# Two-FFN kernel: the second FFN's first product by Strassen's seven half-size products

## The diff under test

Two steps f become a pair. Its 256 hidden rows, the 512 input rows and the 512 tokens are cut in halves, and the first product is made by seven products (2 pieces of 128 input rows x 3 parts = 6 matmuls of 256 tokens each) instead of eight. Between them stand pieces (3 matmuls of 512 columns) of the second product of the pair before. ScalarE keeps one product, VectorE makes seven adds of 128 x 256, and the sigmoid, the gate and the split then act on two 128 x 512 halves. The sums of weight blocks S1 to S4 are made by GpSimd and kept split, and take the room that w_out had: w_out is loaded again and split again for every tile, in a ring of four. The sums of x2 blocks T1 to T4 are made by GpSimd too. Buffers are laid over one another in one arena.

```diff
+HALF = 256
+A11, A12, S1, A22, S2, S3, S4 = range(7)
+B11, B21, B22, T2, T1, T3, T4 = range(7)
+PRODUCTS = ((A11, B11, 0), (S2, T2, 2), (S1, T1, 1), (S4, B22, 3), (A12, B21, 0), (S3, T3, 2), (A22, T4, 3))
+P_A11B11, P_S2T2, P_S1T1, P_S4B22, P_A12B21, P_S3T3, P_A22T4 = range(1, 8)
+USES = {t: 1 + [x[1] for x in PRODUCTS].index(t) for t in range(7)}
+PAIRS = NF // 2
+RING = 4
...
-        X2_LOADS = {0: (0, 1), 5: (2,), 8: (3,)}
-        X2_STEPS = {4: 0, 7: 1, 10: 2, 13: 3}
+        X2_STEPS = {5: B11, 6: B21, 7: B22, 9: T2, 10: T1, 11: T3, 12: T4}
+        X2_PAIRS = {4: B11, 5: B21, 6: B22, 7: T2}
+        ROWS_STEPS = {4 + 2 * p: p for p in range(6)}
+        W_OUT_STEPS = {12: 0, 13: 1}
+        ROWS_PAIRS = {1: 6, 3: 7}
...
+            def load_w_out2(k):
+                if k < 2:
+                    sp.wait_ge(result_stored, 16 * (M0 - 1))
+                elif k < 4:
+                    sp.wait_ge(g_ready, NF * M0)
+                else:
+                    sp.wait_ge(w_out2_ready, k - 1)
+                f = k % NF
+                sp.dma_start(w_out_raw(k), w_out2[f * P:(f + 1) * P, :]).then_inc(w_out2_loaded[k % 2], 16)
+            def load_rows(p):
+                if p == 0:
+                    sp.wait_ge(hid_ready, NF * (M0 - 1) + 1)
+                else:
+                    sp.wait_ge(rows_ready, p)
+                if p == PAIRS - 2:
+                    sp.wait_ge(hid_ready, NF * M0)
+                for e in range(2):
+                    to = rows_raw(p)[:, 2 * e * HALF:2 * (e + 1) * HALF]
+                    sp.dma_start(to.rearrange("p (t c) -> p t c", t=KT),
+                                 w_in2[:, (2 * p + e) * P:(2 * p + e + 1) * P].rearrange("(t p) c -> p t c", p=P)
+                                 ).then_inc(rows_loaded, 16)
...
+            def split_w_out2_lo(k):
+                hi, lo = ring(k)
+                pool.wait_ge(w_out2_hi_done, k + 1)
+                nc.gpsimd.tensor_tensor(lo, w_out_raw(k), hi.bitcast(F32), ALU.subtract).then_inc(w_out2_ready, 1)
+            def sum_rows(p):
+                def raw(a):
+                    return rows_raw(p)[:, a * HALF:(a + 1) * HALF]
+                pool.wait_ge(rows_loaded, 32 * (p + 1))
+                nc.gpsimd.tensor_tensor(raw(S3), raw(A11), raw(S1), ALU.subtract).then_inc(rows_summed, 1)
+                pool.wait_ge(rows_summed, 4 * p + 1)
+                nc.gpsimd.tensor_tensor(raw(S1), raw(S1), raw(A22), ALU.add).then_inc(rows_summed, 1)
+                pool.wait_ge(rows_summed, 4 * p + 2)
+                nc.gpsimd.tensor_tensor(raw(S2), raw(S1), raw(A11), ALU.subtract).then_inc(rows_summed, 1)
+                pool.wait_ge(rows_summed, 4 * p + 3)
+                nc.gpsimd.tensor_tensor(raw(S4), raw(A12), raw(S2), ALU.subtract).then_inc(rows_summed, 1)
+            def sum_x2(i):
+                pool.wait_ge(x2_ready, 7 * i + 1)
+                nc.gpsimd.tensor_tensor(raw_of(T1), raw_of(T3), raw_of(B11), ALU.subtract).then_inc(x2_summed, 1)
+                pool.wait_ge(x2_summed, 4 * i + 1)
+                nc.gpsimd.tensor_tensor(raw_of(T3), raw_of(B22), raw_of(T3), ALU.subtract).then_inc(x2_summed, 1)
+                pool.wait_ge(x2_ready, 7 * i + 3)
+                pool.wait_ge(x2_summed, 4 * i + 2)
+                nc.gpsimd.tensor_tensor(raw_of(T2), raw_of(B22), raw_of(T1), ALU.subtract).then_inc(x2_summed, 1)
+                pool.wait_ge(x2_summed, 4 * i + 3)
+                nc.gpsimd.tensor_tensor(raw_of(T4), raw_of(B21), raw_of(T2), ALU.subtract).then_inc(x2_summed, 1)
...
+                for c in range(KT):
+                    second_piece(mm, f, c)
+            def product(q, j):
+                rows, tokens, bank = PRODUCTS[j - 1]
+                i, r = divmod(q, PAIRS)
+                if j == P_A11B11:
+                    if q == 0:
+                        pe.wait_ge(gated_done, NF * M0 - 1)
+                    else:
+                        pe.wait_ge(c11_ready, q)
+                    if i == 0:
+                        pe.wait_ge(rows_ready, r + 1)
+                elif j == P_S2T2 and q:
+                    pe.wait_ge(u3_ready, q)
+                elif j == P_S1T1:
+                    if q == 0:
+                        pe.wait_ge(gated_done, NF * M0)
+                    else:
+                        pe.wait_ge(c22_ready, q)
+                elif j == P_S4B22 and q:
+                    pe.wait_ge(c21_ready, q)
+                elif j == P_A12B21:
+                    pe.wait_ge(a11b11_kept, q + 1)
+                elif j == P_S3T3:
+                    pe.wait_ge(u2_ready, q + 1)
+                elif j == P_A22T4:
+                    pe.wait_ge(c12_ready, q + 1)
+                if r == 0:
+                    pe.wait_ge(x2_ready, 7 * i + tokens + 1)
+                xh, xl = x2_parts(i, tokens)
+                wh, wl = rows_hi(r, rows), rows_lo(r, rows)
+                for k in range(2):
+                    for t, (w, x) in enumerate(((wh, xh), (wh, xl), (wl, xh))):
+                        last = nc.tensor.matmul(bank_of[bank][:, 0:HALF], w[:, k * P:(k + 1) * P], x[:, k, :],
+                                                start=(k + t == 0), stop=(k == 1 and t == 2))
+                last.then_inc(product_done, 1)
...
+            for q in range(PAIRS * M2):
+                mm, f = divmod(NF * M0 + 2 * q - 2, NF)
+                product(q, P_A11B11)
+                second_piece(mm, f, 0)
+                product(q, P_S2T2)
+                second_piece(mm, f, 1)
+                product(q, P_S1T1)
+                second_piece(mm, f, 2)
+                product(q, P_S4B22)
+                second_piece(mm, f, 3)
+                product(q, P_A12B21)
+                second_piece(mm, f + 1, 0)
+                product(q, P_S3T3)
+                second_piece(mm, f + 1, 1)
+                product(q, P_A22T4)
+                second_piece(mm, f + 1, 2)
+                second_piece(mm, f + 1, 3)
+            second_product(MT - 1, NF - 2)
+            second_product(MT - 1, NF - 1)
...
+            def split_w_out2_hi(k):
+                act.wait_ge(w_out2_loaded[k % 2], 16 * (k // 2 + 1))
+                act.wait_ge(g_used, NF * (M0 - 1) + 4 * k + 4 if k < RING else NF * M0 + k - RING + 1)
+                hi, _ = ring(k)
+                nc.scalar.activation(hi, w_out_raw(k), ACT.Copy).then_inc(w_out2_hi_done, 1)
+            def split_rows_hi(p):
+                act.wait_ge(rows_summed, 4 * p + 4)
+                act.wait_ge(g_used, NF * (M0 - 1) + 2 * p + 2)
+                for these in (slice(0, 4 * HALF), slice(4 * HALF, 7 * HALF)):
+                    nc.scalar.activation(weights[:, p, HIGH:REST][:, these], rows_raw(p)[:, these], ACT.Copy
+                                         ).then_inc(rows_hi_done, 1)
...
+            def keep_a11b11(q):
+                act.wait_ge(product_done, 7 * q + P_A11B11)
+                if q:
+                    act.wait_ge(c11_ready, q)
+                nc.scalar.activation(kept_a11b11, bank_of[0][:, 0:HALF], ACT.Copy).then_inc(a11b11_kept, 1)
+            def sigmoid_even(q):
+                act.wait_ge(c12_ready, q + 1)
+                act.wait_ge(c11_ready, q + 1)
+                if q:
+                    act.wait_ge(odd_gated, q)
+                nc.scalar.activation(nonlin2, h_even, ACT.Sigmoid, scale=1.702).then_inc(even_nonlin_done, 1)
+            def sigmoid_odd(q):
+                act.wait_ge(c22_ready, q + 1)
+                act.wait_ge(c21_ready, q + 1)
+                act.wait_ge(even_gated, q + 1)
+                nc.scalar.activation(nonlin2, h_odd, ACT.Sigmoid, scale=1.702).then_inc(odd_nonlin_done, 1)
+            def split_g2_hi(q, e):
+                act.wait_ge((even_gated, odd_gated)[e], q + 1)
+                act.wait_ge(g_used, NF * M0 + 2 * q + e - 1)
+                nc.scalar.activation(g_hi[:, e, :], (h_even, h_odd)[e], ACT.Copy).then_inc(g_hi_done, 1)
...
+            def split_rows_lo(p):
+                for h, these in enumerate((slice(0, 4 * HALF), slice(4 * HALF, 7 * HALF))):
+                    dve.wait_ge(rows_hi_done, 2 * p + h + 1)
+                    last = nc.vector.tensor_tensor(weights[:, p, LOW:HIGH][:, these], rows_raw(p)[:, these],
+                                                   weights[:, p, HIGH:REST][:, these].bitcast(F32), ALU.subtract)
+                last.then_inc(rows_ready, 1)
+            def split_x2_lo(i, t):
+                dve.wait_ge(x2_hi_done, 7 * i + t + 1)
+                hi, lo = x2_parts(i, t)
+                nc.vector.tensor_tensor(lo, raw_of(t), hi.bitcast(F32), ALU.subtract).then_inc(x2_ready, 1)
+            def add_u2(q):
+                dve.wait_ge(product_done, 7 * q + P_S2T2)
+                dve.wait_ge(a11b11_kept, q + 1)
+                nc.vector.tensor_tensor(u2, bank_of[2][:, 0:HALF], kept_a11b11, ALU.add).then_inc(u2_ready, 1)
+            def add_u4(q):
+                dve.wait_ge(product_done, 7 * q + P_S1T1)
```

(211 more changed lines are left out.)

332 lines of the change are left out of this document (154 added, 178 removed).

## The program it belongs to

```python
def _moe_ref(x, w_in, w_out, s, b):      # first FFN, 512 -> 2048 -> 512
    h = x @ w_in
    r = np.maximum(h, 0.0)
    g = s * (r * r) + b
    return (g @ w_out).astype(np.float32)

def _moe2_ref(x, w_in, w_out):           # second FFN, same sizes
    h = x @ w_in
    g = h * (1.0 / (1.0 + np.exp(-1.702 * h)))
    return (g @ w_out).astype(np.float32)
```

## Where the time went without the edit

| | us |
|---|---|
| median of 3 runs | 1219.49 (1218.57 to 1219.56) |
| profiled execution | 1218.93, its span 1216.9 |
| PE busy | 1204.0 (99%), 6360 matmuls |
| PE weight loads busy | 1050.5 (86%) |
| VectorE (DVE) busy | 607.1 (50%) |
| ScalarE (ACT) busy | 583.6 (48%) |
| GpSimd (POOL) busy | 213.9 (18%) |

### Profiler output for the unedited kernel

One profiled execution on the slowest core, in us unless ns is written; L12 is line 12 of the kernel. 1 busy time (PEld: TensorE's weight loads), 2 busy tenths in 40 slices (PEclk: granted clock), 3 DMA queues, 4 the chain that ended last, 5 costly groups with the idle time before them and its releaser, 6 DMA issues.

```text
span 1216.9 us, 18954 instructions
## 1 busy us (share of the span) xinstructions
PE 1204.0 (99%) x6360; PEld 1050.5 (86%) x6360; DVE 607.1 (50%) x1937; ACT 583.6 (48%) x1751; POOL 213.9 (18%) x244
## 2 busy tenths in 40 slices
PE   8999999999999999999999999999999999999998
PEld 5899999999888888888888888888888888888887
DVE  6788766777666666666434323322223322332222
ACT  6788666776666666666444522222222222222222
POOL 3765212222121212121035400000000000000000
PEclk9999999999999999999999999999999999999999
DMA  7753211311311212030133310100000100100000
GB/s 146 166 138 83 60 35 30 75 36 38 74 33 40 66 31 43 23 81 3 53 105 110 99 47 15 38 18 18 35 18 18 44 10 18 44 9 1 35 1 35
DMA packets 124389, 59.94 MB, mean 49 GB/s; under 512 B 94087, under 2 KB 114055, under 8 KB 124295
## 3 DMA queue, kind: packets, MB, share of 16 engines
q1 hardware_dynamic: 123072, 58.51, 19.3%
q10 hardware_dynamic: 1223, 0.23, 0.1%
HBM read 46.14 MB, written 12.58 MB: 48 GB/s over the span
## 4 chain that ended last, share of the span: by engine, by line
PE 93%; ACT 3%; DVE 2%; issue 1%; POOL 1%; DVEq 0%; POOLq 0%; ACTq 0%
PE psum L655 41%; PE psum L675 21%; PE psum L677 20%; PE psum L596 3%; PE psum L620 3%; PE psum L607 1%; PE psum L584 1%; PE psum L583 1%; ACT attn L775 1%; PE psum L518 1%; ACT qk_hi L762 1%; DVE qk_lo L981 0%; DVE g_lo L1052 0%; PE psum L545 0%; ACT g_hi L829 0%
## 5 line engine op out<-in xcount | busy, mean ns | idle before, releaser
L655 PE MATMUL psum<-x_hi,win_hi 128*128 128x512 f32 (+2 forms) x784 | 297.4, 379 | 0.2 <-DVE ffn L1041 0.2
L655 PE MATMUL psum<-x_lo,win_hi 128*128 128x512 f32 (+2 forms) x784 | 293.7, 375 | 0.0
L655 PE MATMUL psum<-x_hi,win_lo 128*128 128x512 f32 (+2 forms) x784 | 292.7, 373 | 0.0
L655 PEld LDWEIGHTS psum<-x_hi,win_lo 128*128 128x128 f32 x784 | 147.1, 188 | 19.9
L655 PEld LDWEIGHTS psum<-x_hi,win_hi 128*128 128x128 f32 x784 | 147.5, 188 | 19.5 <-DVE ffn L1041 0.4
L655 PEld LDWEIGHTS psum<-x_lo,win_hi 128*128 128x128 f32 x784 | 147.4, 188 | 18.7
L677 PE MATMUL psum<-g_lo,wout_hi 128*128 128x480 f32 (+1 forms) x448 | 163.4, 365 | 0.0
L677 PE MATMUL psum<-g_hi,wout_lo 128*128 128x480 f32 (+1 forms) x448 | 163.0, 364 | 0.0
L677 PE MATMUL psum<-g_hi,wout_hi 128*128 128x480 f32 (+1 forms) x448 | 162.1, 362 | 0.0
L827 ACT ACTIVATE g_hi<-ffn 128x512 fp32r<-128x512 f32 x96 | 60.7, 632 | 196.1 <-PE psum L675 194.5
L675 PE MATMUL psum<-wout_hi,g_hi 128*128 128x512 f32 x384 | 149.4, 389 | 0.0
(11 more groups left out here) (113 smaller groups left out, 1895.4 us busy)
## 6 DMA issues: line engine op xcount, KB each, us to landing
attn<-in_k_dram SPq DMA_DIRECT2D x31, 240.0 KB
attn<-in_v_dram SPq DMA_DIRECT2D x30, 240.0 KB
attn<-x_scratch SPq DMA_DIRECT2D x24, 256.0 KB, 2.7
attn<-in_q_dram SPq DMA_DIRECT2D x31, 192.0 KB
out_dram<-result SPq DMA_DIRECT2D x5, 1024.0 KB, 4.3
result<-in_moe_w_in_dram SPq DMA_DIRECT2D x16, 256.0 KB, 2.9
result<-in_moe_w_out_dram SPq DMA_DIRECT2D x16, 256.0 KB, 2.8
attn<-in_moe_w_in_dram SPq DMA_DIRECT2D x16, 256.0 KB, 3.0
```

What stands on the lines that cost most here:

```text
L655: last = nc.tensor.matmul(dst, w[:, f, kt, :], x, start=(kt + i == 0), stop=(kt == KT - 1 and i == 2))
```

## Forecast, written ahead of the run

The prediction took TensorE's instruction stream to set the second FFN's time: 1219.5 us, less 19 us for the shorter first product, plus 1.5 us of stalls, gives 1202 us, range 1197 to 1212.

## Measured

The kernel now needs 1.3% less time.

| | before | after |
|---|---|---|
| median, us | 1219.53 (1218.57 to 1220.91, 4 runs) | 1204.22 (1202.66 to 1205.87, 4 runs) |
| ratio | | 0.9874, 95% interval 0.9854 to 0.9894 |
| profiled execution, its span | 1218.93, 1216.9 | 1205.65, 1203.8 |
| matmuls | 6360 | 7224 |
| second FFN, first matmul to last matmul start | 686.12 to 1213.33 = 527.2 | 688.13 to 1200.16 = 512.0 |

The kernel became 15.3 us faster. Executions with a lower mean granted clock take longer: of the thirteen executions of the kernel before that stand beside the experiments, nine took 1218.0 to 1219.7 us and four, at a mean of 0.987 to 0.989, took 1227.7 to 1229.8 us (median of all thirteen 1219.26), and since the ratios of the experiments take such executions in, those results are read from medians and traces.

The account below looks back on a forecast made before the run.

Parts of the forecast that it names:

- A matmul of 256 columns costs 0.12 us: Second FFN, first product: 42 narrow matmuls a pair at 0.12 us, 5.04 us, priced from the nearest profile rows.
- The strongest way to be slower: Second FFN: full weight loads not hidden under 256 columns, 0.14 us a matmul, 5.88 us a pair, 1241 us; slower 0.10.
- 0.40 us saved per pair of steps: Second FFN, first product on TensorE: 5.44 us a pair becomes 5.04, saving 19 us over 48 pairs; second product unchanged.
- The stalls: Last tile of the first FFN: one row buffer's load, four GpSimd sums and split near 10.4 us; 1 to 2 us allowed.
- Work off the path: Second FFN, per pair of about 10.5 us: vector work 5.7 us, 6.5 with x2 splits and copies; ScalarE about 4.8 us.
- the tightest chain: Second FFN, each pair: product five, add, sigmoid, gate, split, ending about 1.3 us before TensorE wants it.

## Looking back

### Why the prediction was right

The forecast was 1202 us in a range of 1197 to 1212; the kernel took 1204.2 us, down from 1219.5.

**The main cause.** In the second FFN TensorE works without a gap but for 1.2 us, so the time is the length of its instruction stream, and the stream lost one eighth of the first product's columns. The experiments split this into two parts of opposite sign. Cutting the first product's matmuls in the old kernel from 512 to 256 columns, with nothing else changed, cost 17.0 us (1236.25 us against 1219.26). The new kernel with an eighth product put back took 1237.05 us, and with seven 1204.22 us: one product less brings 32.8 us (33.8 us in the traces of the second FFN, 545.8 against 512.0). The net is 15.8 us by the two medians, and 15.3 us were measured. The two kernels with eight products lie 0.8 us apart, so the loads, sums, adds and splits of the change, which only one of them has, cost next to nothing.

**A matmul of 256 columns costs 0.12 us.** The forecast took this from matmuls of the attention that start 0.12 us apart, though their weights have 96 columns; in the old kernel with halved matmuls it was 0.120 us with 128, and in the new kernel six took 0.71 us, 0.118 each. The strongest way to be slower, 0.14 us because full weight loads would not hide, did not come about. The records of weight loads (188 ns each) overlap one another and the matmuls, six of them within 0.89 us; their length is not their cost. The Trainium skill, "TensorE: Matmul & The Clock Gate", Back-to-back issue gap, gives columns at 2.4 GHz plus about 2.5 ns for an isolated gap. The traces of this case do not agree, and they decide: they show 13.3 ns on top of the columns, at 256 and at 512 alike, in streams where every matmul has a weight load of its own.

**The mis-sized term: 0.40 us saved per pair of steps.** It was 0.34 us (10.54 against 10.88), so 16.3 us over 48 pairs and not 19. The forecast took the second product, 24 wide matmuls a pair (512 columns), as unchanged at 0.227 us each. Right after narrow ones (256 columns) they start 0.233 and 0.236 us apart, and three take 0.70 us and not 0.68. The narrow ones came out a little cheaper (0.118 and not 0.120 us), which gives part of it back. A pair is 24 x 0.2267 + 42 x 0.120 = 10.48 us by the forecast's prices and 10.54 us in the trace, so the seven changes from narrow to wide and back cost 0.06 us net. That this is the width, not the alternation or the new traffic, three kernels show: with the two products of the old kernel in turns, all at one width, a pair stayed at 10.88 us; with narrow runs in the old kernel the first wide matmuls were at 0.233 and 0.236 us too; in the new kernel without the reloads of w_out three of them took 0.70 us as before, and a pair 10.54 us. What in TensorE makes them so stays open.

**The stalls: right in size, wrong in place, so the agreement is luck.** The forecast allowed 1.5 us in the last tile of the first FFN, where one buffer of weight rows goes round in about the time of two steps. That tile ran without a wait. The 1.2 us went in the second and third pair of the second FFN, where the split of a block of weight rows keeps VectorE for 3.08 us ahead of an add that TensorE needs. By itself that split takes 2.09 us; here it began beside a GpSimd operation. By estimate the longest wait, 0.46 us, would not have come about without the 0.99 us that this cost; no run tried it.

**Work off the path.** VectorE got 156 us more work and ScalarE 73 us, and the forecast said that the tightest chain would still end about 1.3 us before TensorE wants it. In a steady pair near 900 us the split of g ends at 908.94 + 0.68 = 909.62 us and TensorE uses it at 911.08: 1.5 us. From 740 to 1190 us VectorE is busy 6.1 us and ScalarE 4.4 us per pair, where the forecast had 6.5 and 4.8. The new kernel without 92 reloads and splits of w_out took 1203.7 us, no different from 1204.2, with 512.0 us in the second FFN like the kernel with them. Putting the products of the old kernel in turns gave no gain either: it cost 2.2 us (1221.5 us), nearly all of it where a tile ends and TensorE's next piece has to wait for ScalarE to copy a bank out.

**The sum.** With the measured terms it is 1219.5 - 16.3 + 1.2 = 1204.4 us; 1204.2 measured. The terms hold in the traces, where the second FFN lost 15.2 us (527.2 to 512.0) against 15.1 by them. That the medians agree to 0.2 us is chance: the four times behind 1204.2 lie at 1202.7, 1202.8, 1205.7 and 1205.9, none near it.

### What to carry to other kernels

When one engine is dense, cost a change as a list of its instructions, each with the start-to-start time of the nearest row of the same width, not its recorded length. Cutting matmuls in two has a price per matmul, 13 ns here: of the 32.8 us that the saved product brought, the halving took 17.0 back (15 us by the 13 ns, the rest by the changes of width), and by the same price narrower pieces would pay it more often; none were tried. Work added to other engines is free up to the slack of its tightest chain; a single long operation in that chain's queue can use the slack up, as the 3.08 us split did here. Cutting it, placing it behind the chain or keeping it apart from GpSimd's operation is what to try next; none of the three was tried here.

### What the runs showed of the hardware

- Changing width costs a little. The first wide matmuls after a run of narrow ones started 233, 236, 229, 232 and 231 ns apart before they settled at 227; the first narrow one behind wide ones starts early in return, 113 to 117 ns before the next instead of 120. Net, one change and back cost about 20 ns with 24 narrow matmuls between (0.04 us for two) and about 9 ns with six (0.06 us for seven).
- A VectorE operation that started while GpSimd was at work was held up, but in these traces only where both its inputs are in SBUF. The gate of the even half (L1370, both inputs in SBUF) overlapped no GpSimd operation in 42 of 48 cases and took 0.69 us; it took 1.33 to 1.34 us in the five that began some 0.5 us into one of 1.29 us, and 0.77 us in the one that began 0.2 us before one ended. In the kernel without the reloads GpSimd's work fell at other times, none beside this gate, and it took 0.69 us in all 48. The split of g (L1378, both inputs in SBUF too) kept its 0.69 us in the 21 cases in which it had begun before the GpSimd operation. The adds with one input in PSUM took 0.42 us either way; one of them (L1342) overlapped a GpSimd operation in 43 of 48 cases. The profile gives the spread (shortest, median, longest, in ns):

```profile
L1370 DVE TENSOR_TENSOR arena_raw<-arena_raw x48: 691/693/1340, 697.0 to 1192.1; 128x512 f32<-128x512 f32 x48
...
L1347 DVE TENSOR_TENSOR arena_raw<-psum,arena_raw x48: 409/425/426, 693.1 to 1189.5; 128x256 f32<-128x256 f32 x48
```

  One of the five cases (start, length):

```profile
759.48 1.29 POOL L593 TENSOR_TENSOR arena_raw<-arena_raw 128x512 f32<-128x512 f32 x1
...
759.98 1.34 DVE L1370 TENSOR_TENSOR arena_raw<-arena_raw 128x512 f32<-128x512 f32 x1 [0.75 <-ACT arena_raw L1087]
```

  The Trainium skill, "SBUF — State Buffer", SBUF: two separate sides, states that VectorE operations with two SBUF inputs and GpSimd operations that read SBUF lock one pair of ports for a whole instruction, and that the one which starts first gets it. The traces agree: the gate that came second was held up, the splits that came first were not, the adds with one SBUF input never. The hold-up is also in the 3.08 us above (both inputs of that split are in SBUF): the same two operations took 2.09 to 2.10 us in five of the six splits of the tile before, and 4.28 us in the one that ran beside three GpSimd sums.
- The clock in the attention's first microseconds is not the same in every execution: 1.2 GHz from 14.3 to 17.7 us in the profiled one after the change, 2.4 GHz in this stretch in the ones without reloads and with the eighth product, which have the same code up to there and began the second FFN 1.7 us earlier. The four times after lie in two pairs, 1202.7 and 1202.8 us with a mean granted clock of 1.000, 1205.7 and 1205.9 us with 0.999. That fits one such drop in each of the slower pair, but only the execution of 1205.7 us has a trace, and 1.7 us are not the whole 3 us between the pairs; the rest stays open.
